# Small attention products regrouped between the MLP blocks of TensorE in a fused linear-attention and two-layer MLP kernel

**Profile.** The page is one execution under the profiler, slowest core; times in us unless marked ns, Lnnn a source line. Parts: engine busy times, 40 slices in busy tenths (PEclk is TensorE's granted clock), DMA queues, the critical chain, the costliest instruction groups (busy, mean ns, idle before and its releaser), DMA issues.

```text
span 843.2 us, 11683 instructions
## 1 busy us (share of the span) xinstructions
PE 836.1 (99%) x4490; PEld 714.1 (85%) x4490; DVE 369.7 (44%) x739; ACT 350.7 (42%) x704; POOL 307.9 (37%) x272
## 2 busy tenths in 40 slices
PE   8999999999999999999999999999999999999998
PEld 7777777777787789999998888888888888999997
DVE  5586786657766653233243223322242223223222
ACT  4867665445545443344665223222232223223222
POOL 4987733333323222223878222222222222222221
PEclk9999999999999999999999999999999999999999
DMA  9983202222111200003441000100010001001001
GB/s 189 247 240 62 43 1 43 43 43 43 26 32 29 43 1 2 1 1 86 128 133 56 1 0 1 51 0 1 1 51 0 1 1 51 0 1 38 1 1 37
DMA packets 83831, 36.40 MB, mean 43 GB/s; under 512 B 73152, under 2 KB 73408, under 8 KB 83776
## 3 DMA queue, kind: packets, MB, share of 16 engines
q1 hardware_dynamic: 82512, 35.26, 16.6%
q10 hardware_dynamic: 1264, 0.41, 0.2%
HBM read 30.93 MB, written 4.72 MB: 42 GB/s over the span
## 4 chain that ended last, share of the span: by engine, by line
PE 95%; DVE 2%; SPq 1%; DMA 1%; issue 1%; POOL 0%; ACT 0%; ACTq 0%; DVEq 0%
PE h L1088 30%; PE y L1123 16%; PE y L1106 16%; PE h L1093 15%; PE y L1127 8%; PE y L1110 7%; PE u L1038 1%; PE u L1055 1%; PE h L1073 1%; PE u L1073 1%; DMA early<-in_q_dram 1%; PE y L1047 0%; SPq L330 0%; DVE g_hi L880 0%; SPq L341 0%
## 5 line engine op out<-in xcount | busy, mean ns | idle before, releaser
L475 POOL TENSOR_TENSOR g_lo<-fold,g_hi 128x512 fp32r<-128x512 f32 (+1 forms) x159 | 188.0, 1182 | 474.5 <-DVE fold L893 282.9
L1088 PE MATMUL h<-x_hi,w_hi 128*128 128x512 f32 (+1 forms) x464 | 170.5, 367 | 0.3 <-ACT x_hi L588 0.3
L1088 PE MATMUL h<-x_hi,w_lo 128*128 128x512 f32 (+1 forms) x464 | 170.6, 368 | 0.0
L890 DVE SCALAR_TENSOR_TENSOR g_hi<-fold,h 128x512 fp32r<-128x512 f32 (+1 forms) x80 | 50.8, 635 | 267.7 <-PE y L1127 233.6
L615 ACT ACTIVATE fold<-h 128x512 f32<-128x512 f32 (+1 forms) x80 | 44.4, 555 | 260.7 <-PE h L1093 260.7
L880 DVE SCALAR_TENSOR_TENSOR g_hi<-h,fold 128x512 fp32r<-128x512 f32 (+1 forms) x78 | 49.5, 635 | 152.3 <-PE y L1110 121.4
L1093 PE MATMUL h<-x_lo,w_hi 128*128 128x512 f32 (+1 forms) x464 | 113.7, 366 | 0.0
L1088 PEld LDWEIGHTS h<-x_hi,w_hi 128*128 128x128 f32 x464 | 87.1, 188 | 12.7 <-ACT x_hi L588 0.7
L1088 PEld LDWEIGHTS h<-x_hi,w_lo 128*128 128x128 f32 x464 | 87.1, 188 | 11.5
L1093 PEld LDWEIGHTS h<-x_lo,w_hi 128*128 128x128 f32 x464 | 85.0, 188 | 10.6
L1106 PE MATMUL y<-g_hi,w_hi 128*128 128x512 f32 (+1 forms) x240 | 90.3, 376 | 0.0
(11 more groups left out here) (150 smaller groups left out, 1245.7 us busy)
## 6 DMA issues: line engine op xcount, KB each, us to landing
w_raw<-in_moe_w_in_dram SPq DMA_DIRECT2D x24, 256.0 KB, 4.2
w_raw<-in_moe_w_out_dram SPq DMA_DIRECT2D x24, 256.0 KB, 3.9
out_dram<-ubuf SPq DMA_DIRECT2D x17, 256.0 KB, 2.4
ubuf<-in_q_dram SPq DMA_DIRECT2D x40, 72.0 KB, 2.4
ubuf<-in_k_dram SPq DMA_DIRECT2D x20, 128.0 KB, 2.5
ubuf<-in_v_dram SPq DMA_DIRECT2D x20, 128.0 KB, 2.6
early<-in_moe_w_in_dram SPq DMA_DIRECT2D x8, 256.0 KB, 4.0
early<-in_moe_w_out_dram SPq DMA_DIRECT2D x8, 256.0 KB, 4.3
```

Source lines behind the costliest of these rows:

```text
L475: nc.gpsimd.tensor_tensor(g_lo[:, n % 2, 0:t], fold[:, n % 2, 0:t], g_hi[:, n % 2, 0:t].bitcast(F32), ALU.subtract).then_inc(glo_done, 1)
L890: nc.vector.scalar_tensor_tensor(out=g_hi[:, n % 2, 0:t], in0=a, scalar=-1.0, in1=h, op0=ALU.add, op1=ALU.max).then_inc(ghi_done, 1)
L1088: nc.tensor.matmul(hidden_bank(n)[:, 0:t], w(f // 4, kk)[:, f_cols(f)], x_hi[:, kk, 0:t], start=(kk == 0 and w is w_in_hi), stop=False)
```

**Starting point.**

- median of three runs: 844.91 us (844.45 to 844.94)
- profiled execution: 844.95 us, its span 843.2 us
- TensorE matmuls (PE) busy: 836.1 us, 99% of the span
- TensorE weight loads (PEld) busy: 714.1 us, 85%
- VectorE (DVE) busy: 369.7 us, 44%
- ScalarE (ACT) busy: 350.7 us, 42%
- GpSimd (POOL) busy: 307.9 us, 37%
- granted TensorE clock: 1.00

**Computes.**

```python
def _attn_ref(q, k, v):                       # q, k, v: (4, 8, 576, 64)
    q_s = softmax of q over the 64 columns of a token
    k_s = softmax of k over the 576 tokens
    kv = np.einsum('bhsd,bhse->bhde', k_s, v)
    return np.einsum('bhsd,bhde->bhse', q_s, kv)

x = attention output as (2304, 512)
h = x @ w_in;   g = softplus(h);  x = g @ w_out       # 512 -> 2048 -> 512
h = x @ w_in2;  g = elu(h);       out = g @ w_out2    # 512 -> 2048 -> 512
```

**Modification.** From block 3 on, `x_product(u)` of a unit that is not the last of its batch moves from its own step 4 to step 3 of unit u + 1, directly behind `kv_product(u + 1)` and ahead of the `down` block. That holds for nine of the twelve units. The last x of a batch (units 7, 11, 15) stays in the loop at its step 4, but is issued behind the `down` block of that turn. On VectorE the copy of x, the normalising of kv and the turning of q come ahead of g (`softplus`); at the last block of a tile whose successor waits for an x, the splitting of the next tile comes behind g on ScalarE and VectorE. `kv_add` waits for the copies of the preceding unit's x, `k_maximum_whole` uses another buffer, and GpSimd's `q2_subtract` moves behind the low parts of weights. The `down` blocks keep their places among the `hidden` blocks.

```diff
-            return [(u, n - at) for u, at in UNIT_AT.items() if 0 <= n - at <= 4]
+            return [(u, n - at) for u, at in UNIT_AT.items() if 0 <= n - at <= 3]
+
+        def closes(u):
+            return u % PAIRS == PAIRS - 1
+
+        def x_behind(n):
+            return [u for u in UNIT_AT if not closes(u) and UNIT_AT[u + 1] + 3 == n]
+
+        def x_alone(n):
+            return [u for u in UNIT_AT if closes(u) and UNIT_AT[u] + 4 == n]
+
+        def x_made_by(u):
+            return u - 1 if u % PAIRS == 0 else u - 2
...
@@ gpsimd
                     for u, step in working(g * FB + f):
-                        if step == 1:
-                            q2_subtract(u)
                         if step == 3:
                             q2_multiply(u)
...
                         for i in FIRST_SLOTS.get(f, ()):
                             w_low(0, i)
+                    for u, step in working(g * FB + f):
+                        if step == 1:
+                            q2_subtract(u)
@@ scalar
-                    if f == FB - 1 and g < 2 * TILES - 1:
+                    if f == FB - 1 and g < 2 * TILES - 1 and not last:
                         act.wait_ge(h_ready, n + 1)
                         if g + 1 >= TILES:
                             evacuated(act, g + 1)
-                        elif last:
-                            act.wait_ge(xT_done, act_copied(last - 1))
-                            act.wait_ge(xT_dve, dve_copied(last - 1))
-                        for kk in range(KB - 1 if last else KB):
+                        for kk in range(KB):
                             split_high(g + 1, kk)
                     (softplus if g < TILES else elu)(n, t)
                     if f == 0 and g > 0:
                         (y_copy if g <= TILES else out_copy)(g - 1)
+                    for u in x_behind(n):
+                        x_copy(u)
...
-                    for u, step in working(n):
-                        if step == 4 and f > 0:
-                            x_copy(u)
...
                     if f == FB - 1 and last:
-                        if UNIT_AT[last] + 4 == n + 1:
-                            x_copy(last)
+                        act.wait_ge(xT_done, act_copied(last - 1))
+                        act.wait_ge(xT_dve, dve_copied(last - 1))
+                        for kk in range(KB - 1):
+                            split_high(g + 1, kk)
+                        x_copy(last)
                         act.wait_ge(xT_done, act_copied(last))
                         act.wait_ge(xT_dve, dve_copied(last))
                         split_high(g + 1, KB - 1)
@@ vector, k_maximum_whole
-                dve.wait_ge(x_done, x_count(u - 1))
-                nc.vector.transpose(qT[:, 0:P], k_max[:]).then_inc(kflip_done, 1)
+                dve.wait_ge(x_done, PAIRS if u == PAIRS else PAIRS + 1)
+                turned = (qT if u == PAIRS else leftT[:].rearrange("p g t -> p (g t)"))[:, 0:P]
+                nc.vector.transpose(turned, k_max[:]).then_inc(kflip_done, 1)
@@ vector, k_maximum_row
-                    dve.wait_ge(xT_done, act_copied(u - 1))
+                    dve.wait_ge(xT_done, act_copied(x_made_by(u)))
@@ vector, kv_add
                 dve.wait_ge(prod_done, u + 1)
+                dve.wait_ge(x_done, x_count(u - 1))
+                if u > PAIRS:
+                    dve.wait_ge(xT_done, act_copied(u - 1))
@@ vector, the loop
                             q2_factors(u)
-                            kv_normalise(u)
-                            q2_turn(u)
...
+                    for u in x_behind(n):
+                        x_copy(u)
+                    for u, step in working(n):
+                        if step == 3:
+                            kv_normalise(u)
+                            q2_turn(u)
                     last = makes_next(g)
-                    if f == FB - 1 and g < 2 * TILES - 1:
-                        for kk in range(KB - 1 if last else KB):
+                    if f == FB - 1 and g < 2 * TILES - 1 and not last:
+                        for kk in range(KB):
                             split_low(g + 1, kk)
                     (softplus if g < TILES else elu)(n, size(g))
...
-                    for u, step in working(n):
-                        if step == 4 and f > 0:
-                            x_copy(u)
                     for u, step in working(n):
                         if step == 0:
                             q2_half_max(u)
...
                     if f == FB - 1 and last:
-                        if UNIT_AT[last] + 4 == n + 1:
-                            x_copy(last)
+                        for kk in range(KB - 1):
+                            split_low(g + 1, kk)
+                        x_copy(last)
                         split_low(g + 1, KB - 1)
@@ tensor
-                    for u, step in working(g * FB + f):
-                        if step == 4 and 0 < f < FB:
-                            x_product(u)
...
-                    for u, step in working(g * FB + f):
-                        if step == 3 and f < FB:
-                            kv_product(u)
+                    if f < FB:
+                        for u, step in working(g * FB + f):
+                            if step == 3:
+                                kv_product(u)
+                        for u in x_behind(g * FB + f):
+                            x_product(u)
                     if f >= 2:
                         (down if g < TILES else down_out)(g, f - 2)
-                    for u, step in working(g * FB + f):
-                        if step == 4 and f == FB:
+                    if f > 0:
+                        for u in x_alone(g * FB + f):
                             x_product(u)
```

More of the change, by code:

```diff
@@ L727, in k_maximum_whole @@
                 dve.wait_ge(kmax_done, n + 1)
-                dve.wait_ge(x_done, x_count(u - 1))
-                nc.vector.transpose(qT[:, 0:P], k_max[:]).then_inc(kflip_done, 1)
+                dve.wait_ge(x_done, PAIRS if u == PAIRS else PAIRS + 1)
+                turned = (qT if u == PAIRS else leftT[:].rearrange("p g t -> p (g t)"))[:, 0:P]
+                nc.vector.transpose(turned, k_max[:]).then_inc(kflip_done, 1)
                 dve.wait_ge(kflip_done, n + 1)
-                nc.vector.reduce_max(k_part[:, 0, :], qT[:, 0:P].rearrange("p (b i) -> p b i", b=4),
+                nc.vector.reduce_max(k_part[:, 0, :], turned.rearrange("p (b i) -> p b i", b=4),
                                      AX.X).then_inc(kpart_done, 1)
@@ L950, in _ @@
                     for u, step in working(n):
-                        if step == 4 and f > 0:
-                            x_copy(u)
-                    for u, step in working(n):
                         if step == 0:
                             q2_half_max(u)
-                            if not at_end(u):
-                                k_maximum(u)
+                    for u, step in working(n):
+                        if step == 0 and not at_end(u):
+                            k_maximum(u)
                     if f == FB - 1 and last:
-                        if UNIT_AT[last] + 4 == n + 1:
-                            x_copy(last)
+                        for kk in range(KB - 1):
+                            split_low(g + 1, kk)
+                        x_copy(last)
                         split_low(g + 1, KB - 1)
```

**Outcome.** About level: a run takes 0.19% more time than it did.

The changed kernel takes 846.44 us (median of 15 runs, 845.72 to 848.04) against 845.02 us (median of 15 runs, 844.45 to 845.45) for the kernel before: a ratio of 1.0019, 95% interval 1.0013 to 1.0026. It is 1.4 us slower. The profiled execution took 847.99 us, its span 846.2 us.

What follows compares the result with a forecast made beforehand. TensorE, busy 99% of the span, was taken to bound the kernel: 844.9 us, less 2.7 us from nine merged units, plus 0.5 us at tile starts, gives 842.7 us, range 840.2 to 844.9 us.

Steps and rivals of the forecast that it cites:

- TensorE bounds the kernel, and no matmul is removed: Whole kernel: TensorE is busy 99% of the span, so only entering and leaving the small products can be saved.
- Merging saves 0.30 us in each of nine blocks, 2.7 us: Nine merged blocks on TensorE: x directly behind kv sheds 0.30 us each, bounds 0.10 and 0.57 us, 2.7 us together.
- The tile starts add 0.5 us: Tile starts: VectorE copies another x ahead of g and splits behind it, adding 0.5 us to TensorE's 0.32 us wait.
- The late g of a merged block costs nothing: Merged blocks: g comes some 3 us later but is used two blocks on, so no wait is counted.
- The strongest way to the other side: Full way out from kv to x, waits of 0.3 us in nine blocks, 1 us at two tile starts: 846-848.7 us; slower 0.14.

**Why the prediction was wrong.**

The forecast was 842.7 us, 840.2 to 844.9 us, a gain of 2.2 us; the kernel took 846.44 us, 1.4 us more than the kernel before. The main cause of the outcome: at the last block of a tile, the change puts VectorE's low splits of the next tile behind g (each x is split in a high part, on ScalarE, and a low part, the rest, on VectorE), and the copy of the batch's last x behind three of those splits. The last high split (on ScalarE), and with it TensorE, waits for that copy: 1.84, 1.48 and 0.98 us at the starts of tiles 1, 2 and 3, where the kernel before waited 0.32, 0 and 0 us. Moving that one copy ahead of the splits on VectorE, and nothing else, brought the changed kernel from 846.44 to 842.08 us, 3.1 us below the 845.20 us of the kernel before in the same series of runs, and TensorE's waits for x from 4.3 to 0.3 us.

- **TensorE bounds the kernel, and no matmul is removed.** Right: TensorE stayed at 99% busy, and the time went where the work in its own stream and its waits went.
- **Merging saves 0.30 us in each of nine blocks, 2.7 us.** The prediction held that an x product directly behind a kv product sheds part of the way into and out of the 64x64 form. The mechanism was right and the size somewhat low: kv and x in one block cost 1.44 us instead of 0.95 + 0.89 us, so 0.40 us each and 3.6 us in all, within the prediction's bounds (0.10 and 0.57 us each). With the nine products put back in blocks of their own the changed kernel took 849.95 us, 3.5 us more. The Trainium skill (TensorEngine Tiling (Array Packing), Key Properties) says that a change of tiling mode drains TensorE. The trace agrees: kv and x have the same 64x64 form, the first x starts before the last kv ends, and the merged block pays 0.40 us less than two separate ones; that the 0.40 us is a drain, no row names.
- **The tile starts add 0.5 us.** This is the step that failed. The waits for x grew from 0.32 us to 4.3 us, by 4.0 us. The prediction saw that VectorE copies one more x in the last block of a tile and "splits behind it", and put 0.5 us on this for all tile starts. The added x is worth 0.35 us at tile 1; the other 3.6 us are the order, for which the prediction did not follow VectorE's queue: g waits for a `down` block (g times w_out) on TensorE, then come g (1.4 us), the maximum of q (0.74 us), three low splits (2.6 us), and only then the copy (0.94 us) that releases the split (0.62 us) for which TensorE waits. With the splits alone put behind g in the kernel before, and nothing merged, it took 852.71 us, 7.5 us more.
- **A slower split.** At the start of tile 2 the three low splits took 1.90 us ahead of g in the kernel before, and 2.61 us behind it in the changed one, where they began at 213.49 while GpSimd made the low part of g (213.06 to 214.35). The Trainium skill (SBUF — State Buffer, Who interferes with whom) says that a VectorE instruction with two SBUF inputs contends with a GpSimd instruction that reads SBUF. The trace agrees: the first of the three splits took 1.41 us and the other two, behind GpSimd's end, 0.68 us each. With the copy moved ahead of the splits, they began at 212.59, after GpSimd's instruction had ended (212.36), and four of them took 2.50 us. So 0.7 us of the wait are this overlap; no run moved GpSimd's instruction alone.
- **The half clock was in no term.** In the profiled run the wait of 1.84 us was followed by 3.4 us at a granted clock of 0.57 of 2.4 GHz, which cost 1.6 us. The runs with a mean clock of 0.998 are some 1.3 us longer than the others, by their medians (847.5 and 846.1 us).
- **The late g of a merged block costs nothing.** The prediction counted no wait for g, which comes some 3 us later in a merged block but is used two blocks on. Right: TensorE shows no wait for g in any of the nine blocks.
- **The strongest way to the other side.** The prediction's rival, 846 to 848.7 us, had waits of 1 us at two tile starts and merged blocks that cost time. The waits came, at three tile starts and up to 1.84 us; the merged blocks saved time. That the measured time lies near this rival's 846 us is in part luck.

The sum that the traces give for the two profiled runs, 3.0 us apart: -3.6 us from merging; +4.0 us of waits; +0.5 us because each of the two new waits, at tiles 2 and 3, costs 0.27 us beyond its idle time (at tile 2 the way from low part to low part grew from 9.05 to 10.80 us, for a wait of 1.48 us); +1.6 us of half clock; and +0.5 us that arose before the first unit of the changed stretch. The last is no part of the change: in the traces of the changed kernel and of three edited versions of it this early part lies from 0.4 us ahead of the kernel before to 1.0 us behind it. So the change itself costs 0.9 us, and 2.5 us with the half clock. The runs without the low clock stand 0.7 to 1.4 us above the median before, those with it 2.2 to 3.0 us.

That the last x of a batch now stands behind a `down` block is not to blame, and helps: with that x back in two batches ahead of that block the kernel took 848.94 us instead of 846.44 us, since the block that frees g's buffer then ends some 0.9 us later, and with it all of VectorE's queue and TensorE's wait (2.37 instead of 1.48 us at tile 2).

**What to carry to other kernels.**

When work moves behind other work on an engine that is far from busy (VectorE 44%), write down its queue from the last event that holds it up to the instruction that releases the bound engine, with the durations of the rows; that sum against the bound engine's own time to the same point is the wait. At the start of tile 2 it was 6.3 us from the start of g to the matmul that was released; TensorE had 4.9 us of work of its own in that time and waited 1.5 us. Put the instruction that releases it ahead of work whose results are needed later. And look at what the first instruction of such a queue waits for: an operand made earlier does not help if its reader is held by something else.

**What the runs showed of the hardware.**

Leaving and entering the 64x64 form once less was worth 0.40 us each time (6.88 + 5.44 us for two blocks instead of 6.39 + 6.33 us), though the matmuls are as many as before.

A wait of TensorE cost more than its idle time: 0.27 us more at tile 2 (10.80 - 9.05 - 1.48).

A low split on VectorE that began while GpSimd worked on the low part of g took 1.41 us instead of 0.69 us (start of tile 2).

The granted clock did not follow the waits in a fixed way. In the changed kernel it fell to half behind the wait of 1.84 us and not behind those of 1.48 and 0.98 us; with the splits put behind g in the kernel before, it fell around waits of 2.37 and 1.87 us and not at 1.50 us; with the last x put back ahead of the w_out block, it fell behind a wait of 1.84 us and not at those of 2.37 and 1.87 us. In the changed kernel, runs with such a stretch, by their mean clock, are some 1.3 us longer than runs without. What decides whether the clock falls stays open.
